# Output projection: hi products as matmuls of 384 columns, sums added by VectorE, and a new order of VectorE's work

## What was changed

From tile 2 (`BY_PE`) to tile 30, gh is multiplied by hi and lo of w_out in one matmul of 384 columns, which leaves two sums in a PSUM bank. ScalarE copies the second, scaled, into `stage`, and VectorE adds the first, scaled, to it, and frees the bank. VectorE's operations between the lo pieces become 4, 4 and 5 where they were 4, 6 and 7; the five that follow stand behind piece 15. The softmax of the taps, which stood around piece 15 of odd tiles, stands ahead of piece 3: its first two operations in odd tiles, the other four in even ones.

```diff
-CONV_TO = (4, 10)
+CONV_TO = (4, 8, CONV.index(("top", 0)))
...
+        def wide(m):
+            return BY_PE <= m < TILES - 1
...
-            if j < 2:
-                return out_ps[:, j, 0:D]
-            return (t32_ps, t2_32_ps)[j - 2][:, 0:D]
+            return row_bank(j)[:, 0:D]
+
+        def row_bank(j):
+            return out_ps[:, j, :] if j < 2 else (t32_ps, t2_32_ps)[j - 2][:]
...
+                if wide(m):
+                    for j in rows_of(m):
+                        wait_row(act, m, j)
+                        nc.scalar.activation(stage[:, u, j, :], row_bank(j)[:, D:2 * D], ACT.Copy,
+                                             scale=out_scale[:, u, j:j + 1]).then_inc(s_out_part, 1)
+                    return
...
+            def sums(m):
+                if wide(m):
+                    for k, j in enumerate(rows_of(m)):
+                        dve.wait_ge(s_out_part, SUB * (m - BY_PE) + k + 1)
+                        nc.vector.scalar_tensor_tensor(stage[:, m % 2, j, :], out_of(m, j), out_scale[:, m % 2, j:j + 1],
+                                                       stage[:, m % 2, j, :], ALU.mult, ALU.add).then_inc(s_out_free, 1)
...
             def tile(m):
-                ahead = m + 2 < TILES
-                taps_ahead = m % 2 == 1 and m + 3 < TILES
+                c = m // 2 + (2 if m % 2 == 1 else 1)
+                if c < CHUNKS and m % 2 == 0:
+                    softmax_ops(c, 2, N_SOFTMAX)
+                elif c < CHUNKS and m > 3:
+                    softmax_ops(c, 0, 2)
                 one_lo(m, 3)
+                if m == 3:
+                    conv_ops(4, CONV_TO[2], N_CONV - 1)
+                sums(m - 1)
                 if m + 1 < TILES:
                     next_rows(m)
-                if ahead:
-                    conv_ops(m + 2, 0, CONV_TO[0])
-                one_lo(m, 7)
-                if ahead:
-                    conv_ops(m + 2, *CONV_TO)
-                one_lo(m, 11)
-                if ahead:
-                    conv_ops(m + 2, CONV_TO[1], N_CONV - 1)
-                if taps_ahead:
-                    softmax_ops((m + 3) // 2, 0, 2)
-                one_lo(m, 15)
-                if taps_ahead:
-                    softmax_ops((m + 3) // 2, 2, N_SOFTMAX)
-                    dve.wait_ge(s_softmax, N_SOFTMAX * ((m + 3) // 2))
+                if m == 3:
+                    softmax_ops(c, 0, 2)
+                if c < CHUNKS and m % 2 == 0:
+                    dve.wait_ge(s_softmax, N_SOFTMAX * c)
+                for k, f in enumerate((7, 11, 15)):
+                    if m + 2 < TILES:
+                        conv_ops(m + 2, (0, *CONV_TO)[k], CONV_TO[k])
+                    one_lo(m, f)
+                if m + 2 < TILES:
+                    conv_ops(m + 2, CONV_TO[2], N_CONV - 1)
...
-                    products = [(gh, f, part) for f in fs for part in range(2)] if with_hi else []
+                    products = [(gh, f, part) for f in fs for part in ((2,) if wide(m) else (0, 1))] if with_hi else []
...
+                            if part == 2:
+                                dst, moved = row_bank(j)[:, 0:2 * D], wo[rows, f, :, :].rearrange("p a d -> p (a d)")
+                            else:
+                                dst, moved = out_of(m, j), wo[rows, f, part, :]
+                            ins = nc.tensor.matmul(dst, a[rows, f % RING, j * P:(j + 1) * P], moved,
+                                                   start=i == 0 and k < 2 and a is gh and f == 0 and part != 1,
```

More of the change, by code:

```diff
@@ L167, in dynconv_mlp @@
         s_out_free = sem("s_out_free")
+        s_out_part = sem("s_out_part")
         s_last_row = sem("s_last_row")
@@ L657, in third_tile @@
             def third_tile():
-                conv_ops(3, CONV_EARLY, CONV.index(("top", 0)))
+                conv_ops(3, CONV_EARLY, CONV_TO[2])
                 one_lo(2, 3)
-                conv_ops(3, CONV.index(("top", 0)), N_CONV - 1)
+                conv_ops(3, CONV_TO[2], N_CONV - 1)
                 softmax_ops(2, 0, 2)
@@ L667, in third_tile @@
                 one_lo(2, 11)
-                conv_ops(4, *CONV_TO)
+                conv_ops(4, *CONV_TO[:2])
                 one_lo(2, 15)
-                conv_ops(4, CONV_TO[1], N_CONV - 1)
+                conv_ops(4, *CONV_TO[1:])
             def tile(m):
-                ahead = m + 2 < TILES
-                taps_ahead = m % 2 == 1 and m + 3 < TILES
+                c = m // 2 + (2 if m % 2 == 1 else 1)
[3 more added lines that the diff above has]
+                    softmax_ops(c, 0, 2)
                 one_lo(m, 3)
+                if m == 3:
+                    conv_ops(4, CONV_TO[2], N_CONV - 1)
+                sums(m - 1)
                 if m + 1 < TILES:
                     next_rows(m)
-                if ahead:
-                    conv_ops(m + 2, 0, CONV_TO[0])
-                one_lo(m, 7)
-                if ahead:
-                    conv_ops(m + 2, *CONV_TO)
-                one_lo(m, 11)
-                if ahead:
-                    conv_ops(m + 2, CONV_TO[1], N_CONV - 1)
-                if taps_ahead:
-                    softmax_ops((m + 3) // 2, 0, 2)
-                one_lo(m, 15)
-                if taps_ahead:
-                    softmax_ops((m + 3) // 2, 2, N_SOFTMAX)
-                    dve.wait_ge(s_softmax, N_SOFTMAX * ((m + 3) // 2))
+                if m == 3:
[8 more added lines that the diff above has]
+                    conv_ops(m + 2, CONV_TO[2], N_CONV - 1)
             def w_top(n):
@@ L1013, in project @@
                             rows = HALVES[half]
-                            ins = nc.tensor.matmul(out_of(m, j), a[rows, f % RING, j * P:(j + 1) * P], wo[rows, f, part, :],
-                                                   start=i == 0 and k < 2 and a is gh and f == 0 and part == 0,
+                            if part == 2:
[4 more added lines that the diff above has]
+                                                   start=i == 0 and k < 2 and a is gh and f == 0 and part != 1,
                                                    stop=i == NG - 1 and len(turns_of(n)) - k <= 2 and a is gl and f == fs[-1],
```

## What the kernel has to compute

```python
# x (4, 4096, 192), weight_gen (4, 4096, 8, 7), w_in (192, 2048), w_out (2048, 192), all float32
w = exp(weight_gen - max(weight_gen)); w = w / (sum(w) + 1e-9)     # softmax over the 7 taps
x_unf[b, s, k] = x_pad[b, s + k]                                   # 6 zero rows ahead of each sequence
attn = einsum('bshk,bskhg->bshg', w, x_unf).reshape(B * S, D)      # causal convolution, 24 channels per head
h = attn @ w_in
g = maximum(0.01 * h, h)
out = g @ w_out                                                    # (16384, 192)
```

## The kernel as it stood

| | before |
|---|---|
| median of 3 runs | 1041.83 us (1041.51 to 1042.75) |
| profiled execution, its time | 1041.82 us |
| its span | 1040.0 us |
| PE (TensorE) busy | 1026.8 us, 99% |
| DVE (VectorE) busy | 876.3 us, 84% |
| ACT (ScalarE) busy | 630.6 us, 61% |
| POOL (GpSimd) busy | 564.7 us, 54% |
| chain that ended last | PE 85%, DVE 13%, ACT 1% |
| granted TensorE clock | 1.00 |

### Its profile

One profiled execution on the slowest core, in us unless ns is written; L12 is line 12 of the kernel. 1 busy time (PEld: TensorE's weight loads), 2 busy tenths in 40 slices (PEclk: granted clock), 3 DMA queues, 4 the chain that ended last, 5 costly groups with the idle time before them and its releaser, 6 DMA issues.

```text
span 1040.0 us, 36259 instructions
## 1 busy us (share of the span) xinstructions
PE 1026.8 (99%) x16467; PEld 738.7 (71%) x16467; DVE 876.3 (84%) x1110; ACT 630.6 (61%) x1332; POOL 564.7 (54%) x369
## 2 busy tenths in 40 slices
PE   8899999999999999999999999999999999999998
PEld 3567766777777777777777777777777777777776
DVE  7999999897997979899797997979989797997511
ACT  5766556656555665565665565665566565566554
POOL 0004555665665565665565666566566556566543
PEclk9999999999999999999999999999999999999999
DMA  9101313111131310213112131210313112111100
GB/s 264 63 16 32 97 20 97 35 42 73 20 96 36 96 36 18 82 36 96 36 32 75 27 97 35 76 54 4 97 35 98 35 29 70 35 36 35 35 18 17
DMA packets 67473, 57.94 MB, mean 56 GB/s; under 512 B 56252, under 2 KB 60604, under 8 KB 65336
## 3 DMA queue, kind: packets, MB, share of 16 engines
q1 hardware_dynamic: 67196, 55.35, 19.0%
q10 hardware_dynamic: 124, 0.29, 0.1%
HBM read 29.34 MB, written 12.58 MB: 40 GB/s over the span
## 4 chain that ended last, share of the span: by engine, by line
PE 85%; DVE 13%; ACT 1%; DMA 0%; issue 0%; ACTq 0%; DVEq 0%
PE h_ps L909 41%; PE out_ps L1014 21%; PE t_ps L1014 21%; DVE conv L593 3%; DVE prod L586 3%; DVE gl L635 3%; PE h_ps L1052 1%; DVE conv L586 1%; DMA xbuf<-in_x_dram 0%; DVE x_top L598 0%; DVE xs L623 0%; DVE wo L615 0%; DVE xs L625 0%; DVE taps L530 0%; DVE x_unscale L565 0%
## 5 line engine op out<-in xcount | busy, mean ns | idle before, releaser
L286 POOL TENSOR_TENSOR gl<-g,gh 128x512 f16<-128x512 f32 x360 | 562.6, 1588 | 466.9 <-ACT g L414 466.9
L412 ACT ACTIVATE gh<-h_ps 128x512 f16<-128x512 f32 x512 | 318.1, 621 | 329.5 <-PE h_ps L909 317.0
L1014 PE MATMUL out_ps<-wo,gh 64*128 64x192 f16 x3840 | 391.3, 243 | 0.0
L1014 PE MATMUL t_ps<-wo,gh 64*128 64x192 f16 x3840 | 391.2, 243 | 0.0
L909 PE MATMUL h_ps<-xT,whA 64*128 64x512 f16 x1920 | 364.3, 376 | 0.5 <-ACT g L414 0.5
L1014 PEld LDWEIGHTS t_ps<-wo,gh 64*128 64x128 f16 x3840 | 323.4, 94 | 26.8
L1014 PEld LDWEIGHTS out_ps<-wo,gh 64*128 64x128 f16 x3840 | 323.4, 94 | 1.4
L414 ACT ACTIVATE g<-h_ps 128x512 f32<-128x512 f32 x512 | 322.8, 631 | 0.0
L593 DVE TENSOR_TENSOR conv<-conv,prod 128x768 f32<-128x768 f32 x186 | 279.7, 1504 | 1.1
L635 DVE TENSOR_TENSOR gl<-g,gh 128x512 f16<-128x512 f32 x152 | 145.0, 966 | 131.9 <-ACT g L414 131.9
L1014 PE MATMUL t_ps<-wo,gl 64*128 64x192 f16 x1920 | 233.4, 243 | 2.4 <-DVE gl L635 2.4
(11 more groups left out here) (96 smaller groups left out, 618.2 us busy)
## 6 DMA issues: line engine op xcount, KB each, us to landing
xbuf<-in_x_dram SPq DMA_DIRECT2D x15, 1344.0 KB, 6.0
out_dram<-stage SPq DMA_DIRECT2D x31, 384.0 KB, 2.3
taps<-in_weight_gen_dram SPq DMA_DIRECT2D x16, 224.0 KB, 6.0
xT_again<-xT SPq DMA_DIRECT2D x29, 64.0 KB, 2.1
rawO<-in_moe_w_out_dram SPq DMA_DIRECT2D x4, 384.0 KB, 9.3
rawA<-in_moe_w_in_dram SPq DMA_DIRECT2D x2, 512.0 KB, 8.1
xbuf<-in_x_dram SPq DMA_DIRECT2D x2, 384.0 KB, 6.2
rawD<-in_moe_w_in_dram SPq DMA_DIRECT2D x1, 512.0 KB, 7.2
```

Source lines behind the costliest of these rows:

```text
L286: nc.gpsimd.tensor_tensor(gl[:, f % RING, :], g[:, f % RING, :], gh[:, f % RING, :], ALU.subtract).then_inc(s_gl_p, 1)
L412: nc.scalar.activation(gh[:, f % RING, :], h_ps[f % GROUP][:], ACT.Prelu, scale=SHRINK, alpha=SLOPE).then_inc(s_gh, 1)
L1014: ins = nc.tensor.matmul(out_of(m, j), a[rows, f % RING, j * P:(j + 1) * P], wo[rows, f, part, :], start=i == 0 and k < 2 and a is gh and ...
```

## Timing with the edit

Change in run time: -0.17%.

| | before | changed |
|---|---|---|
| median, 12 runs each | 1041.70 us (1041.19 to 1043.96) | 1040.81 us (1038.65 to 1041.18) |
| ratio | | 0.9983 (95%: 0.9975 to 0.9991) |
| profiled execution: time, span | 1041.82, 1040.0 us | 1038.73, 1036.9 us |
| DVE busy in the span | 876.3 us | 947.5 us |
| matmuls | 16,467 | 12,755 |

The changed kernel is faster by 0.9 us, where 4.8 was forecast. Its 12 times lie in two groups, five at 1038.7 to 1038.8 us and seven at 1040.8 to 1041.2 us. All 12 show the same mean granted clock, 0.998.

A forecast was written before the change was run, and what follows sets the result against it. TensorE was taken to bound the kernel: 1041.8 us less 4.8 for merged output products, with 0 for lo waits and 0 for the added sums, gives 1037.0 us, range 1034.5 to 1040.0.

The forecast's parts named there:

- the gain of merging two products: Output stages of 29 wide tiles: 1,856 mergers of two 192-column pairs each save a fixed 2.6 ns, 4.8 us in all.
- the price is 0: VectorE's four added sums per tile, 1.5 us, fit behind the lo of piece 3 and cost no time.
- The room: Tightest tiles, near 540 us: next lo ends about 550.1 us, its reader comes near 550.8, leaving 0.7 us.
- I take 0: TensorE's early waits for VectorE's lo, 2.4 us in all: new spacing may remove or sums deepen them; change put at 0.
- the way to the other side: VectorE, full in early tiles, brings piece 7's lo 0.3 us late in most of 29 tiles: 9 us, 1046 us; slower: 0.05.

## Afterwards

### Why the prediction was wrong

- **The main cause.** The wide products (matmuls of 384 columns) gained what they should, 0.16 us per tile and 4.6 us in 29 tiles, and the four sums of one tile, tile 2, gave 3.8 us of it back in tiles 3 and 4. VectorE is behind there, these sums come on top, and TensorE stands still for 1.8 to 2.0 us until they free its banks, with the clock at half speed soon after or in the next wait. From tile 2's copies to tile 4's the changed kernel took 67.5 us in one trace and 70.3 in another, the kernel before 65.7. With tile 2 alone left narrow, so that its sums do not exist, the stretch took 65.4 us and the kernel 1037.05 us instead of 1040.81.
- **Right: the gain of merging two products.** The prediction took a fixed cost of 2.6 ns per pair of matmuls out of two stage lengths, and forecast 4.8 us for 1,856 mergers. The output stage went from 3.96 to 3.92 us, and tiles 5 to 30 from 815.87 to 811.72 us: 4.15 us, or 2.5 ns per merger. The Trainium skill, page "TensorE: Matmul & The Clock Gate", section "Wait — 56ns, not 53.3ns?", states a fixed cost of about 2.5 ns per matmul at the full clock. By that rule the trace agrees, with 2.5 ns, for pairs that run side by side on two halves of the array.
- **Wrong: "the price is 0" for the sums.** This is the step that failed: 3.8 us were measured in its place. The room was worked out in a steady tile near 540 us, where it was indeed enough: no wait of TensorE is left there. The prediction priced no early tile. Around tile 3 VectorE did 44.3 us of work in the 45 us from 100 to 145 us before the change, and TensorE already waited for it. There the sums are paid. With the sums of tile 2 moved ahead of VectorE's other work in tile 3, the kernel took 1038.68 us, 1.6 us above the one with tile 2 narrow; they take 1.30 us.
- **Wrong: "I take 0" for the waits for lo.** The prediction named as the way to the other side that VectorE falls behind in the early tiles, but let it act only if it lasted for 29 tiles. It acted in two. TensorE's stalls there were 3.5 us in one trace (1.98, 0.20 and 1.35) and 5.6 in the other (1.82 and 3.79), against 2.9 before (0.32, 0.48, 1.33 and 0.76).
- **Missing: the clock.** The prediction has no term for it. A stall of 1.98 us was followed by 3.4 us at 1.2 GHz, half of it, 1.7 us, lost to TensorE's work; a wait of 3.79 us had 6.85 us at that clock, of which 5.16 were work, 2.6 us lost. All 22 executions of the changed kernel have a mean clock under 1.00 (0.998, and 0.997 in the one with 6.85 us). But a loss of TensorE is not at once one of the kernel where VectorE is behind: with VectorE's old order, the execution traced with a fall in tile 3 took 1059.31 us and two without any 1059.32 and 1059.36, and with tile 2's sums and the lo of piece 7 both moved ahead 1039.85 and 1040.19 us without a fall, against 1039.38 to 1040.62 with one. So the clock is a companion of the stalls, and its own share of the 3.8 us was not isolated. It does not tell the two groups of times apart either: their mean clock is the same.
- **The order of VectorE's work.** It was rightly put at no gain by itself (the order alone: 1041.74 us against 1041.74), but its role beside the sums was not seen. With the wide products and the old order the kernel took 1059.34 us, since the lo of piece 11, behind six operations of the convolution, came 1.38 us late in every second tile. The prediction worked out the room for piece 7 only.
- **Left open.** How much of the 3.8 us between 1040.81 and 1037.05 is the sums' own time and how much their place is split here by one run, 1.6 and 2.1 us. That split holds for this order of operations: moving the lo of piece 7 as well gave 1040.12 us, with the wait at piece 11 and the clock falling there. In all five traces with a fall of the clock ahead of the last microseconds, TensorE stood still just before it; but waits of 2.06 and 2.08 us near 7 us, in the kernel before and in the one with the sums moved ahead, had no fall behind them, and no run imposed a stall by itself. What makes the upper group of times is open: only its slowest execution was traced. Which part of VectorE's new order saves the late lo of piece 11, the spacing of the convolution or the place of the softmax, was not tried.

### What to carry to other kernels

Work that is put on an engine with room in the steady tiles has to be priced where that engine is fullest, which is often the start: look at its busy time stage by stage, and at the waits that the critical engine already has for it. A resource that one engine freed and two engines free now is freed by the later of them, behind all that its queue holds. And an operation that is cheap in itself can be priced only together with the order around it: here the sums of 28 tiles cost nothing, those of tile 2 cost 3.8 us, and with VectorE's old order the kernel took 22 us more than with tile 2 narrow and the new order (1059.34 against 1037.05).

### What the runs showed of the hardware

- Some short stalls of TensorE were followed by a stretch at half clock. The fall came 0.5 us after the end of a stall of 1.98 us, 0.9 us after one of 2.07 and 0.3 us after one of 1.99, 2.1 us into one of 3.79, and, near 11 us with tile 2 narrow, 1.3 us after one of 2.55. Stalls of 1.82, 1.86, 1.87 and 1.88 us had no fall behind them in these traces, nor had 2.06 and 2.08 us near 7 us: the length of a stall alone does not decide. The stretches lasted 3.4 us, and 6.8 us behind the stall of 3.79.
- The same kernel had two times, 2.2 us apart (medians of the groups 1038.82 and 1040.99 us). In one trace of each a small difference came first: a stall of 1.98 us with the clock falling behind it, or of 1.82 us without. In the first TensorE came to the next lo later and waited 0.20 us there, in the second 3.79: an early loss of 1.7 us of TensorE's work was more than made up. That this is what parts the other executions is not shown.
- VectorE's addition of two operands of 768 columns in SBUF took 0.95 us alone and, for the most part, 1.91 us while GpSimd worked, and the lo 0.69 us alone (at 129.11 us) and 1.63. The Trainium skill, page "SBUF — State Buffer", section "Who interferes with whom", states that a VectorE instruction with two inputs in SBUF contends with a GpSimd instruction that reads SBUF. By that rule these pairs of times agree. An overlap on record did not always slow the operation: one lo took 0.68 us although GpSimd's operation had begun 0.04 us before it. The sum, which has one input in PSUM, took 0.41 us, but GpSimd stood still during all sums of the traces at hand, so that nothing is tested by it.
